# Pooled attention with a Mish FFN: scores with queries as rows, softmax by rows, probabilities turned before the product with the values

### What does this kernel compute?

```python
# q, k, v: (4, 8, 1152, 64) float32;  w_in: (512, 2048);  w_out: (2048, 512)
q_pool = q.reshape(B, H, S // 2, 2, D).mean(axis=3)            # 576 query rows per head
scores = (1 / np.sqrt(D)) * q_pool @ k.transpose(0, 1, 3, 2)   # 576 x 1152 per head
scores = scores - scores.max(axis=-1, keepdims=True)
attn = np.exp(scores)
attn = attn / (attn.sum(axis=-1, keepdims=True) + 1e-09)
attn_out = attn @ v
x = attn_out.transpose(0, 2, 1, 3).reshape(B * 576, 512)       # 2304 tokens
h = x @ w_in
sp = np.where(h > 20, h, np.log1p(np.exp(np.minimum(h, 20))))
out = (h * np.tanh(sp)) @ w_out                                # Mish between two matmuls
```

### What does the change do?

The attention now goes in 9 tiles of 128 queries per pair (the ninth holds the 64 last queries of both heads), 144 in all, with the queries as rows: a tile's scores are three chunks of 128 x 384 in a ring of four PSUM banks. VectorE takes the maximum of the tile's rows straight from PSUM, ScalarE the exponential straight from PSUM with the maximum as its bias and the sum of the row as a second result, and GpSimd scales the probabilities by the reciprocal of that sum. TensorE turns the nine 128 x 128 blocks of a tile four steps after its scores, in three groups, which ScalarE (two) and VectorE (one) copy out of PSUM. The values are stationary, 64 columns for each head, into the lower and the upper half of the partitions of one bank, the turned probabilities of a unit move, and the product goes in four visits, in the four steps after the unit's last tile has been turned. The result comes out already turned for the FFN. The preparation of the next pair's keys and queries shares the third turning bank.

```diff
+    TILES = [(0, 0), (0, 1), (1, 0), (1, 1), (0, 2), (0, 3), (1, 2), (1, 3), (None, TL)]
+    N_TILES = 9 * PAIRS
+    LAST_TILE = N_TILES - 1
...
+    LAG = 4
+    PV_AT = [1, 2, 3, 4]
+    VISITS = [(0, 2), (2, 4), (4, 6), (6, 9)]
+    K_AT = [0, 3, 5]
+    Q_AT = [1, 4, 6, 7]
+    TURNS = [(0, 4), (4, 8), (8, 9)]
+    STEPS = N_TILES + LAG + 4
...
+    def pieces(r):
+        return [(0, 1), (1, 3)] if 3 * r % 4 == 3 else [(0, 2), (2, 3)]
...
+    def prep_of(step):
+        p = step // 9 + 1
+        if p >= PAIRS:
+            return None, 0
+        if step % 9 in K_AT:
+            return "keys", 3 * p + K_AT.index(step % 9)
+        if step % 9 in Q_AT:
+            return "queries", 4 * p + Q_AT.index(step % 9)
+        return None, 0
+    def visits(step):
+        for u in range(UNITS):
+            if step - LAG - unit_end(u) in PV_AT:
+                return [(u, PV_AT.index(step - LAG - unit_end(u)))]
+        return []
...
-        s_ps = [ps(f"s_ps{i}", [PART, 2, 512]) for i in range(2)]
-        o_ps = [ps(f"o_ps{i}", [PART, 512]) for i in range(2)]
-        ring = [ps(f"ring{i}", [PART, 512]) for i in range(2)]
-        y_ps = [o_ps[0], o_ps[1], ring[0], ring[1]]
+        s_ps = ps("s_ps", [PART, 4, 512])
+        o_ps = ps("o_ps", [PART, 512])
+        ring = [ps(f"ring{i}", [PART, 512]) for i in range(3)]
+        y_ps = [o_ps, ring[0], ring[1], ring[2]]
...
+        def prep_bank(kind, i):
+            n = i if kind == "keys" else 3 + i
+            if i < (3 if kind == "keys" else 4):
+                return ring[n % 3][:, 0:CW]
+            return ring[2][:, PART:PART + CW]
+        def prep_read(eng, kind, i):
+            eng.wait_ge(k_lo_done if kind == "keys" else q_lo_done, i + 1)
...
+        def scores_of(r, j):
+            c0, c1 = pieces(r)[j]
+            b0 = (3 * r + c0) % 4
+            return s_ps[:, b0:b0 + c1 - c0, 0:CW]
+        def turned_to(r, j):
+            u, (h, n) = unit_of(r), TILES[r % 9]
+            t0, t1 = TURNS[j]
+            dst = pT[u % 2][:, t0:t1]
+            if h is None:
+                return dst.rearrange("p t (h c) -> p t h c", h=2)[:, :, :, 2 * PART:2 * PART + TAIL]
+            c0 = h * width(u) + n % 2 * PART
+            return dst[:, :, c0:c0 + PART]
+        def turned_from(r, j):
+            t0, t1 = TURNS[j]
+            src = ring[j][:, 0:(t1 - t0) * PART]
+            if TILES[r % 9][0] is None:
+                return src.rearrange("p (t h c) -> p t h c", t=t1 - t0, h=2)
+            return src.rearrange("p (t c) -> p t c", t=t1 - t0)
...
-            def subtract(u, g):
-                hi = 9 - share(u)
-                t0, t1 = (3 * g, min(3 * g + 3, hi)) if u != LAST else [(0, 2), (2, 4), (4, 5)][g]
-                dst = sT[u % 3][:, t0:t1, 0:2 * width(u)]
-                row = m_bc[u % 2][:, 0:2 * width(u)].unsqueeze(1).to_broadcast([PART, t1 - t0, 2 * width(u)])
-                if g == 0:
-                    pool.wait_ge(mbc_ready, 2 * u + 2)
-                pool.tensor_tensor(dst, dst, row, ALU.add).then_inc(sub_done, 1)
+            def normalize(r):
+                pool.wait_ge(recip_done, r + 1)
+                pool.tensor_scalar(probs[r % N_P][:], probs[r % N_P][:], recip[:, r % 4:r % 4 + 1], None,
+                                   ALU.mult).then_inc(p_ready, 1)
...
+            def scores(r):
+                p, (h, n) = r // 9, TILES[r % 9]
+                if r % 9 == 0:
+                    pe.wait_ge(k_lo_done, 3 * (p + 1))
+                    pe.wait_ge(q_lo_done, 4 * (p + 1))
+                for j, (c0, c1) in enumerate(pieces(r)):
+                    if 3 * r + c1 - 1 >= 4:
+                        pe.wait_ge(exp_done, piece_of(3 * r + c1 - 1 - 4) + 1)
+                    for c in range(c0, c1):
+                        dst, cols = s_ps[:, (3 * r + c) % 4, 0:CW], slice(c * CW, (c + 1) * CW)
+                        for q_part in (q_hi[p % 2], q_lo[p % 2]):
+                            first = q_part is q_hi[p % 2]
+                            for g in (0, 1) if h is None else (h,):
+                                c0 = Q_COL[g, n]
+                                last = pe.matmul(dst, q_part[:, c0:c0 + PART], kT[p % 2][:, g, cols],
+                                                 start=first and g == (h or 0), stop=not first and g == (1 if h is None else h))
+                    last.then_inc(s_full, 1)
+            def wait_third_bank(step):
+                kind, i = prep_of(step - 1) if step else ("queries", 3)
+                for before in range(step - 1, -1, -1):
+                    if kind or step > LAG + 1:
+                        break
+                    kind, i = prep_of(before) if before else ("queries", 3)
+                if kind:
+                    prep_read(pe, kind, i)
+                if 0 <= step - 1 - LAG < N_TILES:
+                    wait_kept(pe, step - 1 - LAG, 2)
+            def turn(r, j):
+                t0, t1 = TURNS[j]
+                if j == 0:
+                    pe.wait_ge(p_ready, r + 1)
+                if j < 2:
+                    if r == 0:
+                        prep_read(pe, "queries", 3)
                     else:
+                        wait_kept(pe, r - 1, j)
+                for t in range(t0, t1):
+                    last = pe.transpose(ring[j][:, (t - t0) * PART:(t - t0 + 1) * PART],
+                                        probs[r % N_P][:, t * PART:(t + 1) * PART], ident[:])
+                last.then_inc(turned, 1)
+            def values(u, j):
+                p, w = u // 2, width(u)
+                t0, t1 = VISITS[j]
+                for n in range(3):
+                    if TURNS[n][0] < t1 and t0 < TURNS[n][1]:
+                        wait_kept(pe, unit_end(u), n)
+                if j == 0:
                     pe.wait_ge(v_loaded[p % 2], 32 * (p // 2 + 1))
+                    wait(pe, x_done, u)
+                for t in range(t0, t1):
+                    for h in range(2):
+                        last = pe.matmul(o_ps[h * HALF:(h + 1) * HALF, 0:w], v_sb[p % 2][:, t, h, :],
+                                         pT[u % 2][:, t, h * w:(h + 1) * w], start=(t == 0), stop=(t == KB - 1))
                 last.then_inc(pv_done, 1)
...
+            for step in range(STEPS):
+                if step < N_TILES:
+                    scores(step)
+                if 0 <= step - LAG < N_TILES:
+                    turn(step - LAG, 0)
+                    turn(step - LAG, 1)
+                for u, j in visits(step):
+                    values(u, j)
+                kind, i = prep_of(step)
+                if kind:
+                    wait_third_bank(step)
+                    (turn_keys if kind == "keys" else turn_queries)(i)
+                if 0 <= step - LAG < N_TILES:
+                    if not kind:
+                        wait_third_bank(step)
+                    turn(step - LAG, 2)
+                if step in HIDDEN_AT:
+                    hidden(HIDDEN_AT.index(step))
+            pe.wait_ge(x_done, UNITS)
...
+            def exps(r, j):
+                c0, c1 = pieces(r)[j]
                 if j == 0:
+                    act.wait_ge(bias_ready, r + 1)
+                    if r >= N_P:
+                        act.wait_ge(turned, 3 * (r - N_P + 1))
+                    if r >= 4:
+                        act.wait_ge(sum_done, r - 3)
+                act.activation(probs[r % N_P][:, c0 * CW:c1 * CW].rearrange("p (n c) -> p n c", c=CW),
+                               scores_of(r, j), ACT.Exp, bias=bias[:, r % 2:r % 2 + 1],
+                               accum_out=row_sum[:, r % 4, j:j + 1]).then_inc(exp_done, 1)
+            def keep_turned(r, j):
+                act.wait_ge(turned, 3 * r + j + 1)
+                if j == 0:
+                    wait_pT_free(act, r)
+                act.activation(turned_to(r, j), turned_from(r, j), ACT.Copy).then_inc(kept_act, 1)
             def keep_x(u):
                 b, g = divmod(u // 2, HP)
+                act.wait_ge(pv_done, len(VISITS) * (u + 1))
+                c0 = b * MAIN + u % 2 * 2 * PART
+                last = act.activation(xT[:, g, c0:c0 + 2 * PART], o_ps[:, 0:2 * PART], ACT.Copy)
+                if u % 2 == 1:
+                    c0 = TAIL0 + b * TAIL
+                    last = act.activation(xT[:, g, c0:c0 + TAIL], o_ps[:, 2 * PART:width(u)], ACT.Copy)
+                last.then_inc(x_done, 1)
...
+            for step in range(STEPS):
+                if 0 <= step - 1 - LAG < N_TILES:
+                    keep_turned(step - 1 - LAG, 2)
+                kind, i = prep_of(step - 1) if step else (None, 0)
+                if kind:
+                    (keys_hi if kind == "keys" else queries_hi)(i)
+                if 0 <= step - LAG < N_TILES:
+                    keep_turned(step - LAG, 0)
+                if step < N_TILES:
+                    exps(step, 0)
+                    exps(step, 1)
+                for u, j in visits(step):
```

(231 more changed lines are left out.)

186 lines of the change are left out of this document (30 added, 156 removed).

### Where does the old version spend its time?

The page is one execution under the profiler, slowest core; times in us unless marked ns, Lnnn a source line. Parts: engine busy times, 40 slices in busy tenths (PEclk is TensorE's granted clock), DMA queues, the critical chain, the costliest instruction groups (busy, mean ns, idle before and its releaser), DMA issues.

```text
span 1050.0 us, 15539 instructions
## 1 busy us (share of the span) xinstructions
PE 984.1 (94%) x6384; PEld 903.9 (86%) x6384; DVE 428.2 (41%) x722; ACT 494.4 (47%) x717; POOL 413.8 (39%) x151
## 2 busy tenths in 40 slices
PE   5899999999999999999999988899999999999998
PEld 4798998998989989899899877688888888888897
DVE  4546445455554554645645442533121211312111
ACT  4567767676676767767767653322101110120110
POOL 2558668577676775865857660000000000000000
PEclk9789989998998999999999998899999999999999
DMA  7512112112121121211210111200100000010010
GB/s 170 170 47 56 36 46 69 24 46 69 23 67 48 24 69 46 47 45 47 69 23 2 23 38 44 81 0 1 41 1 1 33 8 1 1 41 1 1 41 21
DMA packets 90502, 42.42 MB, mean 40 GB/s; under 512 B 75840, under 2 KB 81984, under 8 KB 90432
## 3 DMA queue, kind: packets, MB, share of 16 engines
q1 hardware_dynamic: 90432, 41.43, 15.0%
HBM read 36.70 MB, written 4.72 MB: 39 GB/s over the span
## 4 chain that ended last, share of the span: by engine, by line
PE 83%; ACT 9%; DVE 3%; issue 3%; DMA 0%; POOL 0%; SPq 0%; DVEq 0%
PE o_ps L441 23%; PE s_ps L404 8%; PE s_ps L405 6%; PE s_ps L473 6%; PE s_ps L475 6%; PE s_ps L474 6%; ACT sT L580 4%; PE o_ps L494 4%; PE o_ps L495 4%; PE o_ps L496 4%; PE ring L422 3%; PE ring L494 3%; PE ring L496 3%; PE ring L495 3%; ACT sT L562 2%
## 5 line engine op out<-in xcount | busy, mean ns | idle before, releaser
L352 POOL TENSOR_TENSOR sT<-sT,m_bc 128x1536 f32<-128x1536 f32 (+2 forms) x96 | 363.4, 3814 | 199.8 <-ACT m_bc L570 199.8
L441 PE MATMUL o_ps<-v,sT 128*128 128x65 f32 (+1 forms) x2592 | 342.1, 281 | 33.3 <-ACT sT L580 33.3
L441 PEld LDWEIGHTS o_ps<-v,sT 128*128 128x128 f32 x2592 | 331.4, 202 | 40.6 <-ACT sT L580 40.5
L562 ACT ACTIVATE sT<-s_ps 128x512 f32<-128x512 f32 (+1 forms) x288 | 187.5, 651 | 190.8 <-PE s_ps L405 190.1
L697 DVE TENSOR_TENSOR M<-s_ps,M 128x512 f32<-128x512 f32 (+1 forms) x224 | 169.6, 757 | 172.8 <-ACT sT L562 171.6
L404 PE MATMUL s_ps<-q_hi,kT 128*128 128x256 f32 (+1 forms) x576 | 197.0, 355 | 4.3 <-DVE M L697 2.7
L405 PE MATMUL s_ps<-q_lo,kT 128*128 128x256 f32 (+1 forms) x576 | 170.2, 309 | 0.0
L580 ACT ACTIVATE sT<-sT 128x1536 f32<-128x1536 f32 (+1 forms) x96 | 157.2, 1640 | 0.7 <-POOL sT L352 0.3
L611 ACT ACTIVATE t_sb<-s_ps 128x1024 f32<-128x1024 f32 x36 | 36.9, 1026 | 256.1 <-PE s_ps L475 255.5
L758 DVE CAST g_hi<-t_sb 128x1024 fp32r<-128x1024 f32 x36 | 25.0, 694 | 262.5 <-PE ring L496 244.0
L473 PE MATMUL s_ps<-x_hi,w_in_hi 128*128 128x512 f32 (+1 forms) x320 | 118.9, 372 | 6.1 <-DVE w_in_lo L741 6.1
(11 more groups left out here) (55 smaller groups left out, 959.2 us busy)
## 6 DMA issues: line engine op xcount, KB each, us to landing
k_raw<-in_k_dram SPq DMA_DIRECT2D x32, 288.0 KB, 4.2
v<-in_v_dram SPq DMA_DIRECT2D x32, 288.0 KB, 4.2
q_raw<-in_q_dram SPq DMA_DIRECT2D x16, 512.0 KB, 4.9
w_in_raw<-in_moe_w_in_dram SPq DMA_DIRECT2D x8, 512.0 KB, 8.2
w_out_raw<-in_moe_w_out_dram SPq DMA_DIRECT2D x8, 512.0 KB, 5.1
out_dram<-o_sb SPq DMA_DIRECT2D x16, 256.0 KB, 2.4
q_tail<-in_q_dram SPq DMA_DIRECT2D x16, 64.0 KB, 4.5
out_dram<-o_sb SPq DMA_DIRECT2D x4, 128.0 KB, 2.3
```

The lines of the kernel that those rows point to most:

```text
L352: pool.tensor_tensor(dst, dst, row, ALU.add).then_inc(sub_done, 1)
L441: last = pe.matmul(dst[:, c:c + n], src[:, t, i * PART:(i + 1) * PART], rhs, start=(t == 0 and i == 0), stop=(t == KB - 1), skip_group_che ...
L562: act.activation(s_block(u, t).rearrange("p (h c) -> p h c", h=2), s_slot(u, t)[:, :, 0:width(u)], ACT.Copy).then_inc(kept, 1)
```

### How long did it take before?

| | |
|---|---|
| time, median of 3 | 1046.07 us |
| the profiled execution's own time | 1051.8 us |
| its span | 1050.0 us |
| mean granted TensorE clock | 0.958 |
| busy: TensorE matmul, weight load | 984.1 us (94%), 903.9 us (86%) |
| busy: VectorE, ScalarE, GpSimd | 428.2, 494.4, 413.8 us |
| chain that ended last | TensorE 83%, ScalarE 9%, VectorE 3% |

### What happened to the run time?

New time over old: 0.9628, so faster.

The changed kernel takes 1006.46 us (median of 4 runs, 1005.80 to 1007.41); the kernel before took 1045.03 us beside it. The ratio is 0.9628, 95% interval 0.9605 to 0.9651: 39 us less. The profiled execution took 1007.41 us, its span is 1005.6 us.

The account below looks back on a forecast made before the run. TensorE was taken to bound the attention at 3.6 us a tile, with a chain about as long at 3.7; with waits, 4.0 us a tile saves 29 us over 144 tiles, giving 1018 us, range 965 to 1108.

Parts of the forecast that it names:

- the old clock: TensorE in the attention: granted clock of 0.95 before the change, assumed to hold after it, giving 3.6 us a tile.
- the new sum: TensorE's work in the changed attention, priced by starts: 30 us a pair, 31 with changes of operand.
- The halves run side by side: Product with the values: two heads in different column halves overlap, 8.7 us instead of 17.4; taken as likely.
- the other case: Column halves run one after the other: TensorE about 40 us a pair at full clock, 1107 us; slower had 0.33.
- changes of operand: TensorE's work in the attention: they raise it from 30 to 31 us a pair.
- The chain by tiles: Attention: maxima, first exponential freeing the next tile's bank, score chunks, small minimum and hand-overs, 3.7 us a tile.
- the forecast 4.0: Attention time in us a tile, with waits on the third bank; 0.2 us less than before, 144 tiles save 29 us.

### Why the forecast time was right, and its reasons only in part

**The main cause.** The change made the kernel 39 us faster, 1006.5 us in place of 1045.0, and about 27 of them are TensorE's clock. In the attention of the kernel before the granted clock fell to half in most of the pairs of heads (to 0.50, behind 10 of the 12 waits between 100 and 560 us), 0.95 on the mean of that stretch; in the changed kernel it is 1.00 there. The kernel before with nothing changed but seven matmuls, whose result nobody reads, in the 1.7 us for which TensorE waited, once per pair, took 1020.0 us: the clock stayed at 1.00, and more work took 27 us less. Of the other 12 us, 11 are TensorE's shorter pair: at full clock a pair takes 36.2 us in that filled kernel, and in those pairs of the kernel before in which the clock did not fall, and 35.5 us in the changed one, 0.7 us in each of 16 pairs.

**The forecast put both kernels at the old clock: this step failed.** It took the granted 0.95 for a property of the attention and divided the new sum by it. The clock is an outcome of the schedule (1.00 with the wait filled), and was the largest term: without it the change would have been worth some 12 us by estimate (39 less 27). The profile of the kernel before had it: its row of clock slices showed dips, its timeline a 1.69 us wait at 328.4 us, and the clock stood at 0.66 in the ten microseconds behind it.

**The halves run side by side: right, and it decides on which side the time ends.** The forecast priced the product with the values at 8.7 us a pair if the two heads, in different column halves, overlap, and at 17.4 us if not; it gave 1107 us for the other case. With both heads in one half the kernel took 1105.4 us; that the two agree so closely is luck, as a pair of that run took 41.5 us at a clock of 1.00, and the forecast had 40 us of work at the old one, 41.7. The Trainium skill, TensorEngine Tiling (Array Packing), Key Properties, says that different tiles can load weights and multiply in parallel; the trace agrees, 1.02 us for eight records of 256 columns in two halves and 1.88 us in one. The product with the values stands in visits, three of two key blocks and one of three in each unit. With visits read from start to start the overlapped product costs 10.0 us a pair (three visits of 1.02 and one of 1.44 us, three of 1.23 and one of 1.76), a little more than forecast.

**TensorE's sum: every part a little too small.** Forecast were 31 us of work a pair; 35.5 us less 2.2 us of waits leave 33.3. All three parts came out above their price: the product by 1.3 us, the turned blocks at 11.8 us in place of 11 (eight in a row take 0.96 us, 0.12 each), the score passes at 11.4 in place of 10 (six take 1.14 us; the first of them, behind blocks with other operands, takes 0.25 where the forecast had 0.17 for each). The forecast had put 1.3 us aside for changes of operand. The kernel before, in a pair in which the clock did not fall, does 33.9 us (36.2 less waits of 1.7, 0.5 and 0.2). The change saves TensorE 0.6 us of work a pair, leaves its waits about as long, and does no more.

**The chain by tiles: not what binds.** The forecast made maximum, exponential and the next scores a chain of 3.7 us a tile, about as long as TensorE's work, and went to 4.0 us. Its parts were priced well (VectorE's two maxima 0.96 and 0.55 us, the exponential of 768 columns 0.90), yet waits for the exponential cost TensorE 10.4 us in 400, and those for the third bank 14.8, together 2.2 us of a pair's 35.5. Where another order of the same matmuls, one head's key blocks before the other's, cost TensorE 1.09 us a pair, the kernel took 1023.5 us, 17 us longer and 16 times that: TensorE had no time to spare beside a chain.

**So 3.95 us a tile met the forecast 4.0 by two errors that cancel, which is luck:** too little work (31 us a pair, measured 33.3), at too low a clock (0.95, measured 1.00). The forecast 1018 us was 12 us off.

**What stays open.** Filling the wait kept the clock up in the kernel before, so that wait was needed for the falls. But the changed kernel, made to wait about 2.0 us once per pair in the middle of a pair, kept its clock behind 13 of the 16 waits and took 1038.3 us, most of the added 32 us by the waits themselves. And in the kernel before a wait of 1.68 us that ended at 293.87 us left the clock at 1.00, where behind one of 1.69 us that ended at 330.08 us it stood at 0.50. The length of the wait alone does not tell when the clock falls; what else does, these runs do not say. So it is not shown why the changed kernel keeps its clock. Its longest waits between 100 and 560 us are 1.1 us, but no run tried which part of the change it is.

### What carries over to other kernels?

Read the granted clock beside the busy share before pricing a change: TensorE was 94% busy before the change and after it, and 27 of the 39 us between the two are the clock's. Here seven matmuls a pair without purpose, in the right wait, were worth most of a new design. A product with 64 stationary columns per head is cheap only if its two halves stand in different column halves; in one half the same work cost 99 us more here. Price matmuls by the time from start to start, and add what the first one behind a change of operands costs (0.25 us in place of 0.17 for a score pass here).

### What did the runs show of the hardware beyond that?

- Eight value records, four to the lower half and then four to the upper, take 1.03 us, as long as in alternation; twelve, six and six, take 1.93 us in place of 1.44 (256 columns). In this kernel order begins to matter between four and six records in a row for the same half.
- The halves overlap in full float32: 0.128 us per record of 256 columns in two halves, 0.235 us in one.
- An exponential with the sum of the row as a second result brings a record of its own behind it (204 in 400 us, 196 ns each). GpSimd's scaling of 128 x 1152 takes 3.2 us: in the attention it is the busiest engine after TensorE (180 us of 200), and it still has no part in the chain that ended last.

```profile
L404 POOL TENSOR_SCALAR probs<-probs,recip 128x1152 f32<-128x1152 f32 x103 | 329.2, 3202 | 39.9 <-DVE recip L735 39.8
...
L720 DVE TENSOR_REDUCE neg_max<-s_ps 128x2 f32<-128x768 f32 x101 | 96.8, 958 | 73.7 <-PE s_ps L462 71.2
...
L612 ACT ACTIVATE probs<-s_ps,bias 128x768 f32<-128x768 f32 x102 | 91.7, 899 | 16.9 <-DVE bias L726 14.0 <-PE ring L488 2.3
...
L720 DVE TENSOR_REDUCE neg_max<-s_ps 128x1 f32<-128x384 f32 x101 | 55.5, 549 | 8.3 <-PE s_ps L462 8.3
...
L612 ACT ACTIVATION_READ_ACCUMULATOR probs<-s_ps,bias 128x1 f32 x204 | 40.0, 196 | 0.0
```

These are groups of the changed kernel from 100 to 500 us: busy us, mean ns of one, idle before and what ended it.
